# A fused attention and mixture-of-experts kernel: another place for one pair of transposes in every odd attention tile, and the routing of batch 0 and the first slot tile's product brought forward

## What was changed

It has two parts. In `body` on TensorE the odd tiles turn q or k between the two halves of `turn_probs` instead of ahead of both; the even tiles keep it behind both. And the routing is cut in two. Batch 0's noise scale, two largest, ranks and one-hot lanes are made in the last three iterations of the attention (`noise_scale(0)` on ScalarE, `first_sums` and `first_list` on VectorE, `first_places` and `first_tokens` on TensorE in unused columns of the scores' bank). Slot tile 0 is filled from batch 0's tokens of expert 0 alone; its rows are gathered during the attention. Lanes of it that stay free are jumped over by `gap_rows`, so one more slot tile is provided for. Its products and turns (`first_a(0)` to `second_product(0)`) stand between the remaining routing steps of batch 1. Ranks and running sums over tiles are now summed on TensorE (`known_ranks`, `last_ranks`) in place of a copy and a scan on VectorE. `STAGES`, the number of buffers in which GpSimd stages rows of later slots, goes from 10 to 7.

```diff
-    SLOT_TILES = (2 * N) // P + E - 1
+    SLOT_TILES = (2 * N) // P + E
...
+    STAGES = TT - EARLY
     TW = D + 2 * E
...
+    BLOCKS = (NT + 1) * E
@@ -630,14 +645,16 @@
...
+                    if isinstance(it, int) and (it, r) == (LIST_FROM + 1, 8):
+                        pool.wait_ge(rows_first, 16)
+                        pool.wait_ge(first_listed, 1)
+                        pool.sem_inc(copy_due, 1)
+                        gather_x(first_rows(0), 0, x_rows[0:S]).then_inc(xg_first[0], 16)
+                    if isinstance(it, int) and (it, r) == (LIST_FROM + 1, 10):
+                        pool.wait_ge(xg_first[0], 16)
...
-            pool.wait_ge(rows_stored, 16 * (1 + NT // 2))
+            pool.wait_ge(rows_stored, 16 * (NT // 2))
             pool.wait_ge(routed, 1)
-            for t in range(EARLY):
...
+                    if isinstance(it, int) and (it, r) == (LIST_FROM, 2):
+                        noise_scale(0)
+            def noise_scale(b):
+                ts = slice(b * NT, (b + 1) * NT)
+                act.wait_ge(lg_sem, (b + 1) * PAIRS // 2)
+                A.activation(soft[:, ts], lg[:, ts, E:], ACT.Exp).then_inc(softexp_sem, 1)
+                act.wait_ge(softexp_sem, b + 1)
+                A.activation(soft[:, ts], soft[:, ts], ACT.Ln, bias=1.0).then_inc(soft_sem, 1)
...
+            noise_scale(1)
+            scale_o(PAIRS - 1, 5)
+            relu_first(0, 0)
+            act.wait_ge(gap_sem, 1)
+            A.activation(exp1[:], gap[:], ACT.Exp).then_inc(gapexp_sem, 1)
+            act.wait_ge(hb_sem, 1)
+            A.activation(h_sb[:, BANK:], h_ps[:, 1, :], ACT.Relu).then_inc(relu_b, 1)
+            ht_high(0, 0)
+            ht_high(0, 1)
             x_hi(1, 1)
-            relu_first(0, 0)
+            x_hi(2, 0)
+            store_y(0, 0)
+            relu_first(1, 1)
             act.wait_ge(routed, 2)
@@ -932,7 +965,7 @@
...
+            def choices(b):
+                ts = slice(b * NT, (b + 1) * NT)
+                link(V.tensor_copy(idxf[:, ts], idx8[:, ts, 0:2]))
+                if b == 1:
+                    V.tensor_tensor(gap[:], top8[:, :, 1], top8[:, :, 0], ALU.subtract).then_inc(gap_sem, 1)
+                for c in range(2):
+                    link(V.tensor_tensor(pick[:, c, ts], iota_e[:].rearrange("p (o e) -> p o e", o=1).to_broadcast([P, NT, E]),
+                                         idxf[:, ts, c:c + 1].to_broadcast([P, NT, E]), ALU.is_equal))
+                V.tensor_tensor(both[:].rearrange("p (t e) -> p t e", e=E)[:, ts], pick[:, 0, ts], pick[:, 1, ts], ALU.add).then_inc(both_sem, 1)
...
+            def mark_lanes(c, first, n, lane):
+                j = c * TT + first
+                V.tensor_tensor(lane_hot[:, j:j + n], lanes[:].rearrange("p (o k) -> p o k", o=1).to_broadcast([P, n, P]),
+                                lane.rearrange("p (j o) -> p j o", o=1).to_broadcast([P, n, P]), ALU.is_equal).then_inc(lanes_sem, 1)
+            def first_list(it, r):
+                at = (it - LIST_FROM, r)
+                if at == (0, 4):
+                    dve.wait_ge(route_in, 80)
+                    dve.wait_ge(route_consts, 7)
+                    dve.wait_ge(token_consts, 1)
+                    noisy_logits(0)
+                elif at == (0, 6):
+                    best(0)
+                elif at == (0, 8):
+                    best_index(0, NT // 2)
+                elif at == (0, 10):
+                    best_index(NT // 2, NT)
+                elif at == (1, 0):
+                    choices(0)
+                elif at == (1, 4):
+                    link(V.scalar_tensor_tensor(key0[:], both[:, 0:NT * E].rearrange("p (t e) -> p t e", e=E)[:, :, 0], -8.0 * P,
+                                                place0[:, 0:NT * E].rearrange("p (t e) -> p t e", e=E)[:, :, 0], ALU.mult, ALU.add))
+                    first_lanes(0)
+                elif at == (1, 5):
+                    first_lanes(1)
+                elif at == (1, 10):
+                    link(V.tensor_tensor(picked0[:], pick[:, :, 0:NT, :].rearrange("p c t e -> p c (t e)"),
+                                         place0[:, 0:NT * E].rearrange("p (o n) -> p o n", o=1).to_broadcast([P, 2, NT * E]), ALU.mult))
+                    link(V.tensor_reduce(slot0_f[:], picked0[:].rearrange("p c (t e) -> p (c t) e", e=E), AX.X, ALU.add))
+                elif at == (2, 0):
+                    link(V.tensor_copy(slot0_u[:], slot0_f[:]))
+                    link(V.tensor_scalar(lane0_u[:], slot0_u[:], P - 1, None, ALU.bitwise_and))
+                    link(V.tensor_copy(lane0_h[:].rearrange("p c t -> p (c t)"), lane0_u[:]))
+                elif it == LIST_FROM + 2 and r in (2, 4, 6, 8):
+                    n = (r - 2) // 2
+                    mark_lanes(n // 2, n % 2 * (NT // 2), NT // 2, lane0_h[:, n // 2, n % 2 * (NT // 2):(n % 2 + 1) * (NT // 2)])
+                elif at == (2, 10):
+                    link(V.tensor_scalar(short0[:], place0[:, NT * E:NT * E + 1], 9.0 * P, -1.0, ALU.min, ALU.mult))
+                    V.tensor_scalar(gap_rows[0:1, NT:TT + 1, 0:1].rearrange("p t e -> p (t e)"), short0[0:1, 0:1].to_broadcast([1, NT + 1]),
+                                    9.0 * P, None, ALU.add).then_inc(gap_set, 1)
+            def first_lanes(half):
+                ts = slice(half * (NT // 2), (half + 1) * (NT // 2))
+                V.tensor_tensor(lane_hot[:, TT + NT:][:, ts], lanes[:].rearrange("p (o k) -> p o k", o=1).to_broadcast([P, NT // 2, P]),
+                                key0[:, ts].rearrange("p (j o) -> p j o", o=1).to_broadcast([P, NT // 2, P]), ALU.is_equal).then_inc(first_hot, 1)
+            def first_sums(it, r):
+                at = (it - LIST_FROM, r)
+                if at == (1, 2):
+                    dve.wait_ge(scored, 12 * it + r + 3)
+                    link(V.tensor_scalar(place0[:], sc_ps[:, r % 2, 0, HALF:HALF + BLOCKS], 8.0 * P, None, ALU.add))
+                elif at == (1, 7):
+                    dve.wait_ge(scored, 12 * it + r + 3)
+                    V.tensor_copy(slot_token[:, 0:1], sc_ps[:, r % 2, 0, HALF:HALF + 1]).then_inc(first_listed, 1)
             def body(it, first, last):
                 for r in range(12):
                     g = 12 * it + r
+                    if isinstance(it, int):
+                        first_sums(it, r)
                     if not (last and r >= 10):
                         row_max(g + 2, r + 2)
                     copy_last_keys(g, r, it)
...
-            link(V.tensor_tensor_scan(flat(running), flat(keep), flat(per_tile), 0.0, ALU.mult, ALU.add))
-            link(V.tensor_tensor(filled[:], running[:, :, TT - 1:TT].to_broadcast([P, E, TT]),
-                                 iota_t[:].rearrange("p (o t) -> p o t", o=1).to_broadcast([P, E, TT]), ALU.is_gt))
+            noisy_logits(1)
...
+            best_index(NT, TT)
+            choices(1)
+            dve.wait_ge(rank_sem, 1)
...
             link(V.tensor_reduce(tiles_of[:], filled[:], AX.X, ALU.add))
             link(V.tensor_tensor_scan(ends[:], ones_e[:], tiles_of[:], 0.0, ALU.mult, ALU.add))
...
-            link(V.scalar_tensor_tensor(base[:], starts[:].rearrange("p (e o) -> p e o", o=1).to_broadcast([P, E, TT]), float(P),
...
+            ht_low(0, 0)
             dve.wait_ge(token_sem, 1)
-            V.tensor_copy(slot_token[:, 0:EARLY], token_ps[:, 0:EARLY]).then_inc(routed, 1)
+            V.tensor_copy(slot_token[:, 1:EARLY], token_ps[:, 1:EARLY]).then_inc(routed, 1)
+            ht_low(0, 1)
             link(V.tensor_tensor(past[:], ends[0:1, :].rearrange("p (o e) -> p o e", o=1).to_broadcast([1, SLOT_TILES, E]),
                                  iota_s[:].rearrange("p (t o) -> p t o", o=1).to_broadcast([1, SLOT_TILES, E]), ALU.is_le))
...
+            def scores(g, r, h, more=None):
...
+                    last = more(sc_ps[:, c, 0, HALF:])
                 last.then_inc(scored, 1)
...
+            def first_places(dst):
+                pe.wait_ge(both_sem, 1)
+                T.matmul(dst[:, 0:BLOCKS], ones[:], gap_flat[:, 0:BLOCKS], start=True, stop=False)
+                T.matmul(dst[:, 0:NT * E], tri[:], both[:, 0:NT * E], start=False, stop=False)
+                for d in range(1, NT + 1):
+                    last = T.matmul(dst[:, d * E:BLOCKS], ones[:], both[:, 0:BLOCKS - d * E], start=False, stop=d == NT)
+                return last
+            def first_tokens(dst):
+                pe.wait_ge(first_hot, 2)
+                for t in range(NT):
+                    last = T.matmul(dst[:, 0:1], lane_hot[:, TT + NT + t, :], token_ids[:, t:t + 1], start=t == 0, stop=t == NT - 1)
+                return last
+            def places_of(it, r):
+                at = (it - LIST_FROM, r) if isinstance(it, int) else None
+                return first_places if at == (1, 2) else first_tokens if at == (1, 7) else None
+            def turn_probs(g, r, halves=(0, 1)):
                 c = r % 2
```

(153 more changed lines are left out.)

137 lines of the change are left out of this document (57 added, 80 removed).

## What the kernel has to compute

```python
def attn_ref(q, k, v, proj):              # (2, 8, 768, 64), proj (64, 6)
    q_bucket, k_bucket = bucket(q @ proj > 0), bucket(k @ proj > 0)   # 6 bits each
    scores = (q @ k.T) / sqrt(64)
    scores = where(q_bucket == k_bucket, scores, -1e9)
    attn = exp(scores - max(scores)); attn /= sum(attn) + 1e-9
    return attn @ v                        # rows of 8 heads side by side: x (1536, 512)

def moe_ref(x, w_gate, w_noise, noise, w1, w2):   # 8 experts, F = 1024
    noisy = x @ w_gate + log1p(exp(x @ w_noise)) * noise
    top2, top2_w = two largest of each row, softmax over the two
    for e in range(8):
        for k in range(2):
            mask = top2[:, k] == e
            out[mask] += top2_w[mask, k] * (relu(x[mask] @ w1[e]) @ w2[e])

def moe2_ref(x, w_in, w_out):              # d_ff = 2048
    h = x @ w_in
    return (h - tanh(h)) @ w_out
```

## Baseline

| | before |
|---|---|
| median of 3 runs | 965.91 us (964.76 to 966.35) |
| the profiled execution's own time | 963.81 us |
| its span | 962.1 us |
| PE busy in the span | 914.6 us (95%) |
| DVE, ACT, POOL busy | 438.0 us (46%), 360.6 us (37%), 504.3 us (52%) |
| TensorE's share of the chain that ended last | 93% |

### Its profile

How to read it: one execution, slowest core, us unless ns; L and a number is a source line. 1 busy time by engine, 2 the same in 40 slices (tenths; PEclk the granted TensorE clock), 3 DMA queues, 4 the chain that set the end, 5 groups by cost and what they waited for, 6 DMA issues and landing times.

```text
span 962.1 us, 16505 instructions
## 1 busy us (share of the span) xinstructions
PE 914.6 (95%) x5082; PEld 751.9 (78%) x5083; DVE 438.0 (46%) x850; ACT 360.6 (37%) x790; POOL 504.3 (52%) x633
## 2 busy tenths in 40 slices
PE   5999999999995499999999999999899999999997
PEld 4888887887884388888888888887688878887886
DVE  6777778878885524522222222212553333332222
ACT  3677777777775012222222222221222222222221
POOL 5656777777760559987928373768882000000000
PEclk9999999999998599999999999999999999999999
DMA  8421322531203247686733333335432010001001
GB/s 196 144 61 43 81 55 76 149 86 43 50 10 137 73 143 268 214 317 224 245 131 131 131 131 132 118 133 202 139 88 63 26 45 22 22 1 45 1 1 44
DMA packets 101924, 101.41 MB, mean 105 GB/s; under 512 B 69664, under 2 KB 69664, under 8 KB 101344
## 3 DMA queue, kind: packets, MB, share of 16 engines
q1 hardware_dynamic: 90112, 72.74, 24.6%
q0 software_dynamic: 4400, 14.42, 4.9%
q10 hardware_dynamic: 7344, 13.37, 3.9%
HBM read 78.24 MB, written 22.28 MB: 104 GB/s over the span
## 4 chain that ended last, share of the span: by engine, by line
PE 93%; DVE 3%; ACT 1%; issue 1%; DMA 0%; ACTq 0%; POOL 0%; DVEq 0%; POOLq 0%
PE o_ps L1252 7%; PE sc_ps L1230 7%; PE pt_ps L1241 7%; PE h_ps L1349 5%; PE h_ps L1351 5%; PE h_ps L1350 5%; PE y_ps L1396 5%; PE y_ps L1398 5%; PE y_ps L1397 5%; PE d_ps L1470 5%; PE d_ps L1472 5%; PE d_ps L1471 5%; PE g_ps L1447 4%; PE g_ps L1449 4%; PE g_ps L1448 4%; PE prep_ps L1194 3%
## 5 line engine op out<-in xcount | busy, mean ns | idle before, releaser
L579 POOL TENSOR_TENSOR w<-w_raw,w 128x1024 fp32r<-128x1024 f32 x72 | 172.6, 2398 | 6.0
L1093 DVE TENSOR_TENSOR ht_lo<-ht_ps,ht_hi 128x512 fp32r<-128x512 f32 x56 | 36.1, 686 | 219.7 <-ACT ht_hi L825 219.7
L492 POOL TENSOR_SCALAR w<-w_raw 128x1024 fp32r<-128x1024 f32 (+1 forms) x88 | 87.2, 991 | 90.9 <-PE y_ps L1398 72.7
L728 ACT ACTIVATE probs<-sc_ps,stats 128x768 f32<-128x768 f32 x96 | 95.3, 993 | 8.1 <-DVE stats L896 7.5
L894 DVE TENSOR_REDUCE one_max<-sc_ps 128x1 f32<-128x768 f32 x96 | 91.9, 958 | 8.3 <-PE sc_ps L1230 4.7
L1349 PE MATMUL h_ps<-w,xt_hi 128*128 x224 | 91.1, 407 | 0.1
L834 ACT ACTIVATE y_sb<-y_ps 128x512 f32<-128x512 f32 x28 | 16.7, 598 | 197.2 <-PE y_ps L1398 197.2
L1396 PE MATMUL y_ps<-w,ht_hi 128*128 x224 | 87.3, 390 | 2.2 <-DVE ht_lo L1093 2.2
L1351 PE MATMUL h_ps<-w,xt_lo 128*128 x224 | 88.3, 394 | 0.0
L1350 PE MATMUL h_ps<-w,xt_hi 128*128 x224 | 87.9, 392 | 0.0
L1230 PE MATMUL sc_ps<-k,q 128*128 128x384 f32 x384 | 84.7, 342 | 3.3 <-ACT probs L728 3.2
(11 more groups left out here) (219 smaller groups left out, 1803.6 us busy)
## 6 DMA issues: line engine op xcount, KB each, us to landing
w_raw<-in_moe_w SPq DMA_DIRECT2D x32, 1024.0 KB, 5.2
y_slots<-y_sb ACTq DMA_DIRECT2D x28, 256.0 KB, 2.0
x_slots<-x_sb SPq DMA_DIRECT2D x26, 256.0 KB, 3.4
k_in<-in_k SPq DMA_DIRECT2D x32, 192.0 KB, 3.0
q_in<-in_q SPq DMA_DIRECT2D x32, 192.0 KB, 3.4
xg<-x_slots ACTq DMA_DIRECT2D x23, 256.0 KB, 3.5
w_raw<-in_moe_w_in SPq DMA_DIRECT2D x4, 1024.0 KB, 4.7
w_raw<-in_moe_w_out SPq DMA_DIRECT2D x4, 1024.0 KB, 5.2
```

The lines of the kernel that those rows point to most:

```text
L579: G.tensor_tensor(lo, src, hi.bitcast(F32), ALU.subtract).then_inc(w_sem, 1)
```

## Measured

Change in run time: -0.26%.

The changed kernel takes 962.49 us (median of 14 runs, 960.01 to 963.66) against 964.66 us before: a ratio of 0.9974, 95% interval 0.9966 to 0.9981, so 2.2 us faster by the medians and 2.5 us by the ratio. The forecast was 15 us. The profiled execution spans 960.8 us against 962.1 us.

A forecast was written before the change was run, and what follows sets the result against it. The prediction took TensorE to bound the kernel on both sides of the change, standing still only in the routing. Its terms, -14 - 5 + 4 = -15 us, gave 951 us, between 943 and 958 us.

The forecast's parts named there:

- Slot tile 0 in the routing hole: Routing, TensorE standing still from 304.0 to 329.3 us: working slot tile 0 there gains 14 us (12.2 + 1.3 + 0.5).
- The clock: Routing: TensorE's clock, at half for part of the first slot tile's product, would have recovered by then; within the 14 us.
- The turn between the two halves: Odd attention tiles: the wait for the bucket bits is hidden behind the first half of the probabilities, gaining 5 us.
- The count of 0.12 us an odd tile: Attention: of 0.27 us idle before the turn's weight load, 0.12 us a tile counted over 43 tiles, giving 5 us.
- The case for a loss of 19 us: Attention: the moved turn delays the second half 0.4 us in each of 48 odd tiles, giving 975 us; slower had chance 0.02.
- The stalls in the attention: Attention: table loads, some twenty small VectorE steps and a few small matmuls together cost 4 us.
- The two table loads of 1.28 us: ScalarE inside the attention: two added table loads of 1.28 us, part of the 4 us of stalls.
- the third item it named: Attention: a few small matmuls, part of the 4 us of stalls, without a size of their own.
- Weights needed 13 us earlier: Weights needed 13 us earlier may, with three staging buffers fewer, cost a little more; no size given.
- The three staging buffers fewer: Three staging buffers fewer may, with weights needed 13 us earlier, cost a little more; no size given.

## Afterwards

### Why the prediction was wrong

The forecast was 951 us, a gain of 15 us; the gain is 2.2 us by the medians and 2.5 us by the ratio. The large saving that it rested on is real. It is given back mainly in the attention, where the routing steps put on VectorE delay the softmax by about 6 us; a slot tile that no data fills costs another 3.4 us, and weights that now come late 2.8 us. The first was priced too low, the second not seen, the third named without a price. Single stretches are read from one profiled run of each kernel, at ScalarE's rows: attention tiles are numbered 0 to 95, slot tiles from 0.

**Slot tile 0 in the routing hole, forecast 14 us: right.** From the last tile of the attention to the result of slot tile 1 the changed kernel is 13.4 us shorter, and 14.1 us in the changed kernel with the turn put back ahead of both halves. The sum that lists the slots' tokens starts 12.0 us after TensorE's last turn of the attention, where it had started 15.3 us after it. TensorE starts tile 1's first product 23.5 us after that turn, where it had started tile 0's after 25.9 us; with the pace of 12.25 us a tile that would be 14.6 us, of which 1.2 us are lost on either side of it. The clock also held as forecast (8 tenths in the slice where it had been 5).

**The turn between the two halves, forecast 5 us: right in kind, too large.** Alone it is worth 3 us (961.96 against 965.01 us). The idle time ahead of the turn's weight loads nearly vanishes, from 7.1 to 0.8 us between 60 and 200 us, but only 2.5 us of it comes out as time. The count of 0.12 us an odd tile was a guess at that share; the rows give about 0.1 us, and 4.4 us from attention tile 6 to 95, of which the medians show 3. The case for a loss of 19 us counted 48 odd tiles, where the turn stands in 43.

**The stalls in the attention, forecast 4 us: the step that failed.** They cost 7.4 us (the routing part of the change without the moved turn, attention tiles 62 to 95), and 8.4 us in the changed kernel, set against the kernel with the turn moved alone. The main cause is VectorE's added steps. The prediction saw an engine busy 7 to 8 tenths and gave 4 us for all stalls, without a sum. But VectorE takes its steps in the order of its program, and what an added step pushes back is the row maximum for which ScalarE's exponential waits: with the routing part alone that wait went from 2.7 to 9.1 us. Eighteen spare operations of about 0.65 us, put on VectorE in the kernel before and nothing else changed, made the attention 6.1 us longer, 0.36 us each for the 17 that start in it, with the same wait at 9.1 us too. They add as much work as the change does: between attention tiles 62 and 95 VectorE was busy 85.5 us with them, 84.6 us in the changed kernel and 74.6 us in the kernel before. The two table loads of 1.28 us, the price that the prediction named first, cost 1.1 us in the attention: with the logarithm replaced by a copy these tiles lost 5.9 instead of 7.0 us. Of the 7.4 us that leaves under 1 us for the third item it named, the few small matmuls on TensorE (14 in these tiles), which no run has alone. The Trainium skill, "ScalarE: Activation LUTs", section "What ACT_TABLE_LOAD costs", gives about 1283 ns for the load and 2.66 us for a whole switch of sets; the rows show the load at 1.28 us, and no row shows its drain.

**The slot tile more, forecast nothing: a step that was missing.** The new first tile may have free lanes, so 32 slot tiles are provided for in place of 31, while 28 are worked in either. That alone cost the kernel before 3.7 us by the medians, 3.4 us by the ratio (968.78 against 965.08 us), and taking it out of the changed kernel won 3.9 us (958.61 against 962.49 us). It is lost after the last slot tile: in three kernels with 32, the changed one among them, TensorE's first work of the dense part waits 5.2 to 6.0 us with no releaser that the profile shows, where it had waited 2.9 us for ScalarE. The 16 matmuls that follow took 5.9 us at a mean granted clock of 0.61 in the kernel before with 32 tiles, and 5.4 us at 0.68 in the kernel before, so the clock is the smaller part. With 31, tiles 26 and 27 are worked in unrolled steps and three are jumped over; with 32 both are in the loop and four are jumped over. That this jump is the wait is argued from the code and not shown. One trace speaks against a fixed price: the changed kernel without table loads in the attention, with 32 tiles as well, waited 3.5 us, for ScalarE. In the three others an instruction transfer of the DMA begins 2.4 us before the wait ends, but with 31 tiles such transfers stand 1.2 to 3.1 us ahead too, so what the long wait is stays open.

**Weights needed 13 us earlier, forecast "a little": 2.8 us.** They were in fact needed about 7.5 us earlier, as the attention ended later than before. TensorE now comes to expert 2 before its weights are split and waits 0.6 us. Some 11 us later its weight load waits 0.43 us for VectorE's marks of the tail, whose last sum took 2.57 us instead of 0.43, and TensorE then shows 1.5 us of issue at the entry of the loop over tiles. The sum is slow where GpSimd splits weights at the same time: 2.57 us beside a splitting step of 2.39 us, 0.43 us just behind the splitting. The Trainium skill, "SBUF — State Buffer", section "SBUF: two separate sides", has a VectorE operation with two SBUF inputs and a GpSimd operation that reads SBUF lock each other out of a shared port pair for the length of the instruction; the two durations agree with it. That the missing slack of TensorE's queue makes the 1.5 us visible was only argued. The three staging buffers fewer, named with the same "little", were not tried alone.

Together, in the changed kernel's profiled run: a start 1.9 us later, in part chance, 2.8 us won up to attention tile 60, 6.9 lost up to tile 95, 13.4 won, 2.8 lost at slot tiles 5 and 6, 0.2 won over the tiles that follow and 3.4 lost at the dense part, which leaves the dense part 1.4 us earlier and the span 1.3 us shorter. By medians the moved turn gives 3 us and all the rest nothing: with the turn put back the kernel takes 965.22 against 965.08 us. What stays open is why the kernel without the table loads came out 3.7 us faster as a whole, when its attention explains 1.1 us.

### What to carry to other kernels

Work moved into the gaps of an engine that works in order costs time when that engine is in a loop of waits with the bound one: do not take the price from its idle share. Here about half of the added time came out, and it took a run with spare operations to say so. The wait that grows shows where the time goes but not how much: moving the turn alone doubled the same wait, from 2.7 to 5.5 us, while the attention became shorter. A change that provides for a rare case, one more slot tile that no data fills, has a cost in the code that is always run; time that bound by itself. And when the stage ahead ends earlier, look at once which supplies were just in time before.

### What the runs showed of the hardware

One more never-executed tile moved the whole kernel by 3.4 us by the ratio, mainly through a wait of TensorE of 6.0 us, with no releaser in the profile, in place of one of 2.9 us. And the same VectorE sum of two 128x256 fp32 operands took 0.43 us just behind GpSimd's splitting, 1.14 us beside a splitting step of 1.09 us, and 2.57 us beside one of 2.39 us. The first 36 us scattered by up to 2.3 us among kernels that hardly differ there: the granted clock between 25 and 30 us was 0.50 in the changed kernel, 0.65 in the kernel before and 1.00 in the changed kernel with 31 slot tiles, which stood 1.9 us ahead of the changed kernel at attention tile 6.
